# First softmax of a pooled-attention block: the transpose leaves TensorE from the second batch on

### Which function is being tuned?

```python
p_packed = sm_attn(p, k, v)               # first softmax: 32 x 576 a head
out = sm_attn(q, p_packed, p_packed)      # second softmax: 576 x 32 a head
x = out.transpose(0, 2, 1, 3).reshape(4608, 512)
h = x @ w_in                              # 512 -> 2048
x = (h * tanh(softplus(h))) @ w_out       # 2048 -> 512
h = x @ w2_in
return (h - tanh(h)) @ w2_out
```

### Which lines change?

Batch 0 is transposed on PE as before, but in five blocks of up to 128 keys instead of six of 96; `v` is laid out to match. From batch 1 on, `tr_a1` is gone. DVE transposes `a1` inside 32x32 blocks into `t1`, and SP regroups it: four DMAs store `t1` to a buffer in HBM in runs of 32 floats (128 bytes), SP waits for all four, and four DMAs load it back into `a1T` in runs of 128 floats (512 bytes). In the even tiles `scores_p` moves to chunks 3 and 6, the DVE transposes to 5 and 8, `packed_rows` to 9 and 12; in tile 0 they stand in 7 and 10, 9 and 13, 12 and 15. `scores_q` of r = 0 moves from chunk 0 to chunk 1.

```diff
-    KEYS = 96
-    KJ = S // KEYS
+    KJ = -(-S // P)
...
+    by_keys = [nc.dram_tensor(f"by_keys{i}", (32, NB, QH, 32), F32).ap() for i in range(2)]
...
-            v_nat = sb(ctx, "v_nat", [KEYS, NR, KJ, QH, D])
+            v_nat = sb(ctx, "v_nat", [P, NR, KJ, QH, D])
             pT = sb(ctx, "pT", [P, NR, P])
             a1 = sb(ctx, "a1", [P, S])
-            a1T = sb(ctx, "a1T", [KEYS, KJ, P])
+            a1T = sb(ctx, "a1T", [P, KJ, P])
+            t1 = sb(ctx, "t1", [P, NB, 32])
...
+            def regroup_a1(G):
+
+                sp.wait_ge(t1_ready, G - NR + 1)
+                sp.wait_ge(packed_ps_done, G)
+                for h in range(QH):
+                    sp.dma_start(by_keys[G % 2][:, :, h, :], t1[h * 32:(h + 1) * 32, :, :]).then_inc(t1_stored, 16)
+                sp.wait_ge(t1_stored, 64 * (G - NR + 1))
+                for i in range(4):
+                    n = len(range(i, NB, 4))
+                    sp.dma_start(a1T[i * 32:(i + 1) * 32, 0:n, :],
+                                 by_keys[G % 2].rearrange("k t h n -> k t (h n)")[:, i::4, :]).then_inc(a1T_in, 16)
...
             load_v(1, 1)
             load_w1_out(7)
+            regroup_a1(2)
             load_q(1, 0)
...
                     store_y1(2 * b - 1)
                 if b + 2 < B:
-                    for r in range(NR):
-                        load_kp(b + 2, r)
-                        load_v(b + 2, r)
+                    load_kp(b + 2, 0)
+                if b >= 1:
+                    regroup_a1(NR * (b + 1))
+                if b + 2 < B:
+                    load_kp(b + 2, 1)
+                    load_v(b + 2, 0)
+                regroup_a1(NR * (b + 1) + 1)
+                if b + 2 < B:
+                    load_v(b + 2, 1)
                     load_q(b + 2, 0)
                 store_y1(2 * b)
                 if b + 2 < B:
@@ -326,7 +350,7 @@
...
             def tr_a1(G):
                 pe.wait_ge(a1_ready, G + 1)
                 for j in range(KJ):
-                    c = (j // 3) * 512 + (j % 3) * P
-                    last = nc.tensor.transpose(at(G)[0:KEYS, c:c + P], a1[:, j * KEYS:(j + 1) * KEYS], ident[:, :])
+                    last = nc.tensor.transpose(at(G)[0:keys(j), j * P:(j + 1) * P], a1[:, j * P:j * P + keys(j)], ident[:, :])
                 last.then_inc(a1T_ps_done, 1)
 
             def packed_rows(G):
                 b, r = G // NR, G % NR
                 pe.wait_ge(v_in[r], 16 * (b + 1))
-                pe.wait_ge(a1T_ready, G + 1)
+                if b == 0:
+                    pe.wait_ge(a1T_ready, 2 * G + 2)
+                else:
+                    pe.wait_ge(a1T_in, 64 * (G - NR + 1))
+                    if r == 0:
+                        pe.wait_ge(a1_ready, G + 2)
+                    else:
+                        pe.wait_ge(packedT_ready, G)
                 for j in range(KJ):
                     for h in range(QH):
                         rows = slice(h * NP, (h + 1) * NP)
-                        last = nc.tensor.matmul(at(G)[rows, 0:D], a1T[:, j, rows], v_nat[:, r, j, h, :],
+                        last = nc.tensor.matmul(at(G)[rows, 0:D], a1T[0:keys(j), j, rows], v_nat[0:keys(j), r, j, h, :],
                                                 start=j == 0, stop=j == KJ - 1)
                 last.then_inc(packed_ps_done, 1)
...
                     packed_w(0, (c + 1) // 2)
-                elif c == 7 or c == 11:
-                    scores_p(NR + (c - 7) // 4)
-                elif c == 9 or c == 13:
-                    tr_a1(NR + (c - 9) // 4)
-                elif c == 10 or c == 14:
-                    packed_rows(NR + (c - 10) // 4)
+                elif c == 7 or c == 10:
+                    scores_p(NR + (c - 7) // 3)
+                elif c == 12 or c == 15:
+                    packed_rows(NR + (c - 12) // 3)
 
             def attention_tile0_late(c):
-                if c == 10 or c == 14:
-                    tr_packed(NR + (c - 10) // 4)
+                if c == 12 or c == 15:
+                    tr_packed(NR + (c - 12) // 3)
 
             def attention_even(b, c):
                 if c == 0:
                     packed_w(b, NF - 1)
-                elif b + 1 < B and (c == 3 or c == 8):
-                    scores_p(NR * (b + 1) + (c - 3) // 5)
-                elif b + 1 < B and (c == 5 or c == 10):
-                    tr_a1(NR * (b + 1) + (c - 5) // 5)
-                elif b + 1 < B and (c == 6 or c == 11):
-                    packed_rows(NR * (b + 1) + (c - 6) // 5)
+                elif b + 1 < B and (c == 3 or c == 6):
+                    scores_p(NR * (b + 1) + (c - 3) // 3)
+                elif b + 1 < B and (c == 9 or c == 12):
+                    packed_rows(NR * (b + 1) + (c - 9) // 3)
 
             def attention_even_late(b, c):
-                if b + 1 < B and (c == 6 or c == 11):
-                    tr_packed(NR * (b + 1) + (c - 6) // 5)
+                if b + 1 < B and (c == 9 or c == 12):
+                    tr_packed(NR * (b + 1) + (c - 9) // 3)
 
             def attention_odd(b, c):
                 if b + 1 == B:
                     return
-                if c == 0 or c == 2:
-                    scores_q(NR * (b + 1) + c // 2)
+                if c == 1 or c == 2:
+                    scores_q(NR * (b + 1) + c - 1)
                 elif c == 4 or c == 8 or c == 12:
                     packed_w(b + 1, c // 4 - 1)
...
+                if G > NR:
+                    act.wait_ge(t1_ready, G - NR)
+                elif G >= 1:
                     act.wait_ge(a1T_ps_done, G)
                 nc.scalar.activation(halves(a1), halves(at(G))[:, :, 0:HT], ACT.Exp, bias=nbias1[r], scale=SCALE,
                                      accum_out=sum1[r]).then_inc(a1_ready, 1)
...
             def drain_a1T(G):
-                r = G % NR
+
                 dve.wait_ge(a1T_ps_done, G + 1)
                 if G >= 1:
                     dve.wait_ge(packed_ps_done, G)
-                nc.vector.tensor_copy(a1T[:, :, :].rearrange("p (a j) n -> p a (j n)", a=2),
-                                      halves(at(G))[0:KEYS, :, 0:3 * P]).then_inc(a1T_ready, 1)
+                nc.vector.tensor_copy(a1T[:, 0:4, :].rearrange("p j n -> p (j n)"), at(G)[:, 0:4 * P]).then_inc(a1T_ready, 1)
+                last = KJ - 1
+                nc.vector.tensor_copy(a1T[0:keys(last), last, :], at(G)[0:keys(last), last * P:KJ * P]).then_inc(a1T_ready, 1)
+
+            def transpose_a1(G):
+                dve.wait_ge(a1_ready, G + 1)
+                if G > NR:
+                    dve.wait_ge(a1T_in, 64 * (G - NR))
+                nc.vector.transpose(t1[:, :, :].rearrange("p t n -> p (t n)"), a1[:, :]).then_inc(t1_ready, 1)
+
+            def invert_sum1(G):
+                r = G % NR
+                dve.wait_ge(a1_ready, G + 1)
                 nc.vector.tensor_scalar(sume1[r], sum1[r], EPS, None, ALU.add).then_inc(sume1_ready, 1)
                 dve.wait_ge(sume1_ready, G + 1)
                 nc.vector.reciprocal(rinv1[r], sume1[r]).then_inc(rinv1_ready, 1)
...
-                    elif c == 3 or c == 8:
-                        find_max1(G + (c - 3) // 5)
-                    elif c == 5 or c == 10:
-                        drain_a1T(G + (c - 5) // 5)
-                    elif c == 6 or c == 11:
-                        drain_packed(G + (c - 6) // 5)
-                        drain_packedT(G + (c - 6) // 5)
+                    elif c == 3 or c == 6:
+                        find_max1(G + (c - 3) // 3)
+                    elif c == 5 or c == 8:
+                        transpose_a1(G + (c - 5) // 3)
+                        invert_sum1(G + (c - 5) // 3)
+                    elif c == 9 or c == 12:
+                        drain_packed(G + (c - 9) // 3)
+                        drain_packedT(G + (c - 9) // 3)
...
-            a = a.reshape(n, 2, 4, length // 96, 96, d).transpose(0, 1, 4, 3, 2, 5).reshape(n, 2, 96, -1)
+            a = np.concatenate([a, np.zeros((n, 8, -length % 128, d), a.dtype)], axis=2)
+            a = a.reshape(n, 2, 4, -1, 128, d).transpose(0, 1, 4, 3, 2, 5).reshape(n, 2, 128, -1)
```

More of the change, by code:

```diff
@@ L120, in mlp_attention_kernel @@
         a1T_ps_done, a1T_ready = sem("a1T_ps_done"), sem("a1T_ready")
+        t1_ready, t1_stored, a1T_in = sem("t1_ready"), sem("t1_stored"), sem("a1T_in")
         packed_ps_done, packed_ready = sem("packed_ps_done"), sem("packed_ready")
@@ L149, in wait_down, with keys @@
                 engine.wait_ge(y_done, (T + 1) * KC)
+        def keys(j):
+            return min(P, S - j * P)
         def halves(t):
@@ L328, in scores_p @@
                 elif b >= 1:
-                    pe.wait_ge(packedT_ready, G)
+                    pe.wait_ge(a1_ready, G)
                 for h in range(QH):
@@ L555, in exp1 @@
                 act.wait_ge(nbias1_ready, G + 1)
-                if G >= 1:
+                if G > NR:
+                    act.wait_ge(t1_ready, G - NR)
+                elif G >= 1:
```

(21 more changed lines are left out.)

### What did one profiled run look like?

How to read it: one execution, slowest core, us unless ns; L and a number is a source line. 1 busy time by engine, 2 the same in 40 slices (tenths; PEclk the granted TensorE clock), 3 DMA queues, 4 the chain that set the end, 5 groups by cost and what they waited for, 6 DMA issues and landing times.

```text
span 1519.1 us, 23383 instructions
## 1 busy us (share of the span) xinstructions
PE 1492.7 (98%) x9968; PEld 1297.5 (85%) x9968; DVE 519.1 (34%) x924; ACT 557.4 (37%) x1097; POOL 47.5 (3%) x42
## 2 busy tenths in 40 slices
PE   4999999999999999999999999999999999999999
PEld 2899999898999989899888888888888888888887
DVE  5543343534334343444422222222222222222222
ACT  2645454555545455555322222222222222222222
POOL 0000000000000000000110010101000010101000
PEclk9999999999999999999999999999999999999999
DMA  6843232333323330234201000010101000010000
GB/s 221 278 141 116 97 117 81 101 109 103 122 91 117 96 110 19 72 112 140 75 1 56 1 29 28 3 54 1 56 0 56 0 28 29 1 56 1 28 0 28
DMA packets 57528, 105.31 MB, mean 69 GB/s; under 512 B 3664, under 2 KB 18000, under 8 KB 57424
## 3 DMA queue, kind: packets, MB, share of 16 engines
q1 hardware_dynamic: 57424, 103.82, 20.8%
HBM read 84.93 MB, written 18.87 MB: 68 GB/s over the span
## 4 chain that ended last, share of the span: by engine, by line
PE 97%; DVE 1%; ACT 1%; DMA 0%; issue 0%; SPq 0%; ACTq 0%
PE y_ps L479 9%; PE y_ps L478 9%; PE y_ps L477 9%; PE h_ps L498 9%; PE h_ps L500 9%; PE y_ps L514 9%; PE y_ps L512 9%; PE h_ps L499 9%; PE y_ps L513 9%; PE h_ps L460 5%; PE h_ps L462 4%; PE h_ps L461 4%; PE at_ps L391 2%; PE at_ps L352 1%; PE at_ps L374 1%; PE at_ps L342 1%
## 5 line engine op out<-in xcount | busy, mean ns | idle before, releaser
L612 ACT ACTIVATE t_h<-h_ps 128x512 f32<-128x512 f32 x144 | 86.1, 598 | 599.6 <-PE h_ps L500 599.6
L477 PE MATMUL y_ps<-g_hi,w_out_hi 128*128 128x288 f32 x1024 | 301.6, 295 | 0.0
L479 PE MATMUL y_ps<-g_hi,w_out_lo 128*128 128x288 f32 x1024 | 301.3, 294 | 0.0
L478 PE MATMUL y_ps<-g_lo,w_out_hi 128*128 128x288 f32 x1024 | 300.9, 294 | 0.0
L788 DVE TENSOR_TENSOR g_lo<-g_all,g_hi 128x512 fp32r<-128x512 f32 x144 | 99.8, 693 | 557.1 <-ACT g_hi L617 557.1
L779 DVE TENSOR_TENSOR g_lo<-g_all,g_hi 128x288 fp32r<-128x288 f32 x256 | 117.7, 460 | 348.6 <-ACT g_hi L608 347.5
L498 PE MATMUL h_ps<-up_hi,w_in_hi 128*128 128x512 f32 x576 | 224.1, 389 | 0.0
L500 PE MATMUL h_ps<-up_hi,w_in_lo 128*128 128x512 f32 x576 | 224.1, 389 | 0.0
L499 PE MATMUL h_ps<-up_lo,w_in_hi 128*128 128x512 f32 x576 | 224.1, 389 | 0.0
L512 PE MATMUL y_ps<-w_out_hi,g_hi 128*128 128x512 f32 x576 | 224.1, 389 | 0.0
L513 PE MATMUL y_ps<-w_out_hi,g_lo 128*128 128x512 f32 x576 | 224.1, 389 | 0.0
(11 more groups left out here) (79 smaller groups left out, 1525.2 us busy)
## 6 DMA issues: line engine op xcount, KB each, us to landing
w_in_raw<-in_moe_w_in SPq DMA_DIRECT2D x32, 1024.0 KB, 5.0
kT<-in_k SPq DMA_DIRECT2D x16, 576.0 KB, 4.1
v_nat<-in_v SPq DMA_DIRECT2D x16, 576.0 KB, 4.5
qT<-in_q SPq DMA_DIRECT2D x16, 576.0 KB, 4.1
x_layer<-y_sb SPq DMA_DIRECT2D x64, 144.0 KB, 1.9
up_lo<-x_layer SPq DMA_DIRECT2D x9, 1024.0 KB, 5.0
out_y<-y_sb SPq DMA_DIRECT2D x36, 256.0 KB, 2.3
w_raw<-in_moe_w_out SPq DMA_DIRECT2D x16, 512.0 KB, 3.7
```

Source lines behind the costliest of these rows:

```text
L477: nc.tensor.matmul(y_ps[j][:, 0:HT], w_out_hi[:, c, js], gh, start=c == 0, stop=False)
L478: nc.tensor.matmul(y_ps[j][:, 0:HT], w_out_hi[:, c, js], gl, start=False, stop=False)
L479: last = nc.tensor.matmul(y_ps[j][:, 0:HT], w_out_lo[:, c, js], gh, start=False, stop=c == FC - 1)
```

### What were the times without the change?

| | before |
|---|---|
| median of 3 runs | 1521.33 us |
| profiled execution | 1520.89 us |
| its span in the trace | 1519.1 us |
| PE busy | 1492.7 us (98%) |
| DVE busy | 519.1 us (34%) |
| ACT busy | 557.4 us (37%) |
| chain that ended last, PE's share | 97% |
| granted PE clock | 9 (90% or more of full speed) in every slice |

### What happened to the run time?

The kernel now needs 1.9% more time.

The kernel after takes 1550.62 us (median of 4 runs, 1548.13 to 1552.17); beside it the kernel before took 1521.51 us (1521.03 to 1521.85). The ratio is 1.0192, 95% interval 1.018 to 1.0204: slower by 29 us.

What follows compares the result with a forecast made beforehand. PE, busy nearly throughout and in order, was taken to bound layer 1. Without waits the time would be 1510 us; 35 us of stalls against 11 us saved gave 1545 us, range 1509 to 1578 us.

Steps and rivals of the forecast that it cites:

- Gain of the work removed: PE in layer 1: transposes removed and fewer key blocks save 11 us, giving 1510 us if nothing waits.
- the transposes: Six PE transposes fewer per head group save 0.66 us; 14 groups give back 9.2 us.
- five key blocks instead of six: First softmax's product with v, 0.88 us for six blocks: five save at most 0.15 us a group, about 2 us.
- The trip against its time: PE waits for the trip through memory: stalls of about 1.7 and 3.5 us, 5 us a batch.
- issues and landings: Trip through memory: four issues, a landing, four more issues, another landing, 6.8 us in all.
- the short runs: The trip's 2304 runs of 128 bytes add an estimated 2 us.
- 7.1 us of time: From one packed_rows to the next, three chunks of 18 matmuls leave the trip 7.1 us; the first group has about as much.
- The load of v ahead in the queue: Second group's trip runs behind a load of v that takes 4.5 us to land, worth some 2 us more.
- one stall of 5 us by seven batches: PE's stalls for the trip, 5 us a batch, make 35 us in seven batches.

### Why was the prediction right?

The forecast was a slowdown to 1545 us, in a range of 1509 to 1578 us; measured were 1550.62 us against 1521.51 us before. Its reason was that the new way of transposing, a trip through memory of four stores and four loads, takes longer than the time that PE's program leaves for it, and that PE, which is busy 98% of the span and works in order, then stands still. That is the main cause. With PE's wait for the trip taken away (the product reads the identity matrix instead), and all its DMAs still running, the kernel took 1513.1 us; without the trip altogether 1509.7 us; with the wait, 1550.6 us. That the number came within 6 us is in part luck, as the terms below show: the stalls were priced 4 us too dear, and 8.8 us of slower clock were left out.

The sum closes with three of the runs: the work taken from PE is worth 11.8 us (1521.4 to 1509.7 us without the trip); the waits in the first tile, with their tail, cost 18.1 us (1509.7 to 1527.7 us with the products placed later in the other tiles); the waits in batches 2 to 7, with theirs, cost 22.9 us (1527.7 to 1550.6 us). -11.8 + 18.1 + 22.9 = 29.2 us.

**Gain of the work removed: size right, one of its two terms wrong.** Forecast were 9.2 us from the transposes and about 2 us from five key blocks instead of six; measured were 11.8 us in all. The transposes were priced from start to start of the neighbouring matmuls (0.66 us for six), which takes the overlap out, and that holds: without the trip each later batch takes 1.27 us less (86.47 instead of 87.74 us), where two groups were to give 1.32 us. The five blocks gave nothing: the product's 40 matmuls take 0.90 us where the 48 took 0.88 us. Of the 11.8 us the other 2.6 us came from places not priced. In the trace without the trip layer 1's first matmul starts at 32.53 us instead of 33.49 us (32.6 to 33.0 us in the other runs of the new program, so some of this is scatter). PE's two waits of 1.5 us for the copy of the transpose in tile 0 went too, in exchange for shorter ones of 0.20 and 0.97 us. Together that is 2.8 us, which closes the term to about 0.3 us.

**The trip against its time: right in kind, too long for the first group.** The forecast held 6.8 us for issues and landings, 2 us for the short runs, and 7.1 us of time. Per batch it expected stalls of 1.7 us (first group of heads) and 3.5 us (second, where its own terms add up to 3.7 us). In batches 2 to 7 the first stall was between 0 and 0.98 us and the second 2.3 to 3.1 us, or 0.48 us in the last batch. Two sizes made the first smaller. The trip needs 4.2 us for the stores, 1.3 us to the issue of the last load and 2.1 us to its landing, 7.6 us, and not 8.8; and it has 7.7 us (244.24 to 251.98 us in the trace of after), since the other group's scores also stand in those three chunks.

**The load of v ahead in the queue: right.** It was priced at some 2 us in the second group. With that load issued behind the trip the five stalls fell from 14.3 to 4.9 us, 1.9 us each, and the kernel to 1537.7 us. The Trainium skill, page "DMA: Bandwidth & Descriptors", section "Two DMAs through the same engine are not ordered", says that descriptors within one queue of one DMA engine start in order. The traces agree: in the third of these trips the stores landed after 2.7 us (median of the four) with the load behind them and after 4.1 us with it ahead.

**What the forecast missed: tile 0 isn't like the other tiles.** It multiplied one stall of 5 us by seven batches. In tile 0 the two trips stalled PE by 14.9 us, for two reasons. The first is the time given: VectorE's transposes stand three and two chunks ahead of the products there and four in the later tiles, so PE gets to the products 3.7 and 3.5 us after the first store's issue, and not the 7.1 us of the forecast (7.7 and 6.9 us in a later batch). The first trip took 7.9 us, much as elsewhere, and PE waited 4.18 us. This is read from the trace; no run gave these two trips more time. The second is the queue: before the second trip SyncE has just issued 5.1 MB in nine transfers; the DMA engines are full until 84 us, the stores take 7.25 us to issue instead of 2.6 us, the trip takes 14.2 us, and PE waits 10.68 us. With that trip issued ahead of those transfers it took 8.3 us, and the stall was 5.07 us. So the 35 us of stalls that were forecast came out as 31.2 us, by a smaller price for six batches (16.4 us) and a much larger one for the first. That the two errors nearly cancel is luck.

**What it also missed: the clock behind a stall.** The traces of after and of the kernel without the trip differ by 1546.3 - 1507.5 = 38.8 us. Of this, the stalls explain 31.2 - 1.2 = 30.0 us (the kernel without the trip has waits of 0.20 and 0.97 us left in tile 0). The other 8.8 us is about what matmuls at the lower clock level cost. Over 6 us from about the end of the stalls of 4.18, 2.89, 2.96 and 3.14 us the mean granted clock was 0.72, which loses 6 x 0.28 = 1.7 us each time; over 6 us after the 10.68 us stall it was 0.64, which loses 2.2 us. Together that is 8.9 us. With the products placed later, where the stalls of batches 2 to 7 are gone, the mean granted clock from 110 to 660 us is 1.00 instead of 0.99, and the time is 22.9 us lower while the stalls there were 16.4 us.

### What carries over to other kernels?

Work taken from a saturated, in-order engine is worth its time only if its substitute is never waited for; so work out the substitute's whole latency (issues, landing, issues, landing) and what is ahead of it in the same queue, stage by stage, and place the consumer behind that. Here, in six batches, the same trip was free of PE stalls when the products stood at chunks 10 and 15 instead of 9 and 12, and a batch then took the same 86.5 us as without any trip. In the first tile it stalled PE by 4.2 us where it was given 3.7 us, and by 10.7 us where a burst of prefetches was ahead of it as well. Read a stage with other traffic, such as a first tile, by itself and don't multiply the steady one.

### What did the runs show of the hardware?

Four stores in runs of 128 bytes took 2.6 us to issue, 0.65 us each, against 1.77 us for four loads in runs of 512 bytes; a load of k of 576 KB took 0.43 us. Each 72 KB store landed after 2.2 us with little ahead of it (first group, third of the seven batches), hardly later than the 144 KB stores of the layer's output (2.0 us).

A short stall doesn't always lower the clock. After stalls of 2.89, 2.96 and 3.14 us the granted clock of the next 3 us was 0.66, 0.50 and 0.67; after 2.31 and 3.01 us it stayed at 1.00:

```profile
355.00:358.00 3.00, 3.00 (x56) 2.82 (x57) 0.83 (x3) 0.84 (x2) 0.00 (x0) 1.00 0.36 108
...
446.00:449.00 3.00, 3.00 (x33) 2.64 (x25) 0.58 (x2) 0.42 (x2) 0.00 (x0) 0.50 0.39 82
```

The Trainium skill, page "TensorE: Matmul & The Clock Gate", section "What's actually happening", says that the clock has two levels, 1.2 and 2.4 GHz, and falls to the lower when PE has been idle; the trace agrees, with starts 0.24 and 0.13 us apart at the two. With the second trip of tile 0 issued earlier, the clock fell after a stall of 2.16 us (0.60 over the next 3 us) and stayed at 1.00 after stalls of 2.32 and 2.61 us, so the length of such a stall alone does not decide it. What lets some escape was not tried. That the tails differ from stall to stall would fit the wider spread of after (4 us over four runs) than of before (0.8 us); no run shows that they cause it.
